# A ring of five split-weight buffers instead of four, with splits three steps ahead in block 0

**Trace summary.** One profiled execution on the slowest core, in us unless ns is written; L12 is line 12 of the kernel. 1 busy time (PEld: TensorE's weight loads), 2 busy tenths in 40 slices (PEclk: granted clock), 3 DMA queues, 4 the chain that ended last, 5 costly groups with the idle time before them and its releaser, 6 DMA issues.

```text
span 1096.8 us, 24215 instructions
## 1 busy us (share of the span) xinstructions
PE 1048.2 (96%) x10096; PEld 847.0 (77%) x10096; DVE 670.8 (61%) x1580; ACT 445.8 (41%) x662; POOL 74.7 (7%) x38
## 2 busy tenths in 40 slices
PE   7188999999999999999999999999999999999998
PEld 5176677788788888778888778888868888888887
DVE  7856699544678744568735559844468754444433
ACT  4323664543354532355442345342335352223332
POOL 4011100342000010000010000010000000000000
PEclk9699999999999999999999999999999999999999
DMA  7006576765866644856544756554666564476673
GB/s 231 0 4 189 173 254 226 233 189 171 242 173 173 188 117 117 247 152 194 168 137 117 204 173 194 167 158 117 133 200 189 156 189 118 117 220 197 191 196 104
DMA packets 79564, 184.23 MB, mean 168 GB/s; under 512 B 9056, under 2 KB 26464, under 8 KB 79456
## 3 DMA queue, kind: packets, MB, share of 16 engines
q1 hardware_dynamic: 79456, 182.68, 57.9%
HBM read 152.76 MB, written 29.88 MB: 167 GB/s over the span
## 4 chain that ended last, share of the span: by engine, by line
PE 87%; DVE 8%; ACT 3%; issue 2%; DMA 0%; POOL 0%; ACTq 0%; SPq 0%; DVEq 0%
PE y_ps L1053 34%; PE h_ps L1037 34%; PE slot L892 3%; PE slot L997 3%; PE slot L957 2%; PE slot L977 2%; PE slot L1007 2%; PE slot L945 1%; PE slot L969 1%; ACT lanes L543 1%; DVE lanes L726 1%; PE y_ps L880 1%; DVE inv_lane L732 1%; DVE g_sb L799 1%; DVE gq L689 1%
## 5 line engine op out<-in xcount | busy, mean ns | idle before, releaser
L1037 PE MATMUL h_ps<-x_hi,w_hl 128*128 128x512 f32 x1152 | 362.7, 398 | 7.0 <-DVE w_hl L786 4.1
L1053 PE MATMUL y_ps<-g_hi,w_hl 128*128 128x512 f32 x1152 | 367.2, 400 | 0.0
L1037 PEld LDWEIGHTS h_ps<-x_hi,w_hl 128*128 128x128 f32 x1152 | 212.6, 189 | 61.6 <-issue 8.3
L1053 PEld LDWEIGHTS y_ps<-g_hi,w_hl 128*128 128x128 f32 x1152 | 211.4, 188 | 53.0 <-issue 6.0
L603 ACT CAST g_hi<-g_sb 128x512 fp32r<-128x512 f32 x192 | 119.2, 621 | 286.5 <-DVE g_sb L799 150.3
L1053 PE MATMUL y_ps<-g_lo,w_hl 128*128 128x512 f32 x576 | 226.1, 392 | 0.0
L1037 PE MATMUL h_ps<-x_lo,w_hl 128*128 128x512 f32 x576 | 223.4, 395 | 0.0
L813 DVE TENSOR_TENSOR g_lo<-g_sb,g_hi 128x512 fp32r<-128x512 f32 x192 | 132.8, 691 | 85.9 <-ACT g_hi L603 85.4
L1053 PEld LDWEIGHTS y_ps<-g_lo,w_hl 128*128 128x128 f32 x576 | 108.5, 188 | 24.4
L1037 PEld LDWEIGHTS h_ps<-x_lo,w_hl 128*128 128x128 f32 x576 | 108.6, 189 | 23.5
L804 DVE TENSOR_TENSOR g_sb<-h_ps,e_sb 128x512 f32<-128x512 f32 x96 | 66.2, 690 | 90.1 <-ACT e_sb L598 88.6
(11 more groups left out here) (100 smaller groups left out, 891.6 us busy)
## 6 DMA issues: line engine op xcount, KB each, us to landing
w_hl<-w_parts SPq DMA_DIRECT2D x320, 384.0 KB, 3.2
w_parts<-w_hl SPq DMA_DIRECT2D x32, 768.0 KB, 4.4
w_raw<-w_in SPq DMA_DIRECT2D x32, 192.0 KB, 4.4
w_raw<-w_out SPq DMA_DIRECT2D x32, 192.0 KB, 4.5
k_sb<-k_tok SPq DMA_DIRECT2D x6, 768.0 KB, 6.0
kq_t<-q_t SPq DMA_DIRECT2D x12, 384.0 KB, 6.6
v_sb<-v_tok SPq DMA_DIRECT2D x6, 768.0 KB, 7.8
y_out<-out_sb SPq DMA_DIRECT2D x18, 256.0 KB, 3.8
```

The source lines that it names most:

```text
L1037: last = nc.tensor.matmul(h_ps[s % 2][:], w_hl[:, 0, ring, w, c * P:(c + 1) * P], x[:, m, c, :], start=(c, n) == order[0], stop=(c, n) == ...
L1053: last = nc.tensor.matmul(y_ps[c][:], w_hl[:, 1, ring, w, cols], g[:, g_buffer(s), :], start=f == 0 and n == 0, stop=f == FC - 1 and n == 2)
```

**Timings so far.**

| | before |
|---|---|
| median of 3 runs | 1099.8 us (1099.21 to 1101.17) |
| profiled execution, its time | 1098.51 us |
| its span in the profile | 1096.8 us |
| TensorE matmul busy | 1048.2 us, 96% |
| TensorE weight load busy | 847.0 us, 77% |
| VectorE busy | 670.8 us, 61% |
| ScalarE busy | 445.8 us, 41% |
| GpSimd busy | 74.7 us, 7% |
| mean granted TensorE clock | 0.986 of full speed |

**Reference program.**

```python
k_n = k / (norm(k, axis=-1) + 1e-6)
for t in range(S):                       # S = 768
    y[:, :, t] = einsum('bhd,bhde->bhe', q[:, :, t], state)
    v_old = einsum('bhde,bhd->bhe', state, k_n[:, :, t])
    state += beta[:, :, t] * einsum('bhd,bhe->bhde', k_n[:, :, t], v[:, :, t] - v_old)
x = y as (3072 tokens, 384)
h = x @ w_in;   x = where(h > 0, h, exp(min(h, 0)) - 1) @ w_out
h = x @ w_in2;  x = (h * sigmoid(1.702 * h)) @ w_out2
```

**Modification.** The ring of split weights has five buffers instead of four, and in block 0 the split runs three steps ahead instead of two; three splits instead of two stand before block 0's attention, and the raw weights of step 2 are loaded before block 0's queries, betas and values instead of after them. As 32 steps don't divide by five, a step's buffer now depends on the block, and the semaphore counts are worked out by `ring_of` and `loads_to_ring`. The loads of block 1 also wait for the store of their own step. The squares of the keys lose their own tensor and lie in `out_sb`, the buffer of the output; from the fourth block's keys on, the squares wait until the output stored last has left it.

```diff
-RAW_RING, SPLIT_RING = 4, 4
-AHEAD = 2
+RAW_RING, SPLIT_RING = 4, 5
+AHEAD = 3
...
+def ring_of(s, it):
+    return (it * STEPS + s) % SPLIT_RING
+
+def loads_to_ring(s, it):
+    at = it * STEPS + s
+    return sum(n % SPLIT_RING == at % SPLIT_RING for n in range(STEPS, at + 1))
...
-        sq = sb("sq", [P, HEADS, D])
...
         out_sb = sb("out_sb", [P, DC, TOK])
+        sq = out_sb[:].rearrange("p c t -> p (c t)").rearrange("p (h d) -> p h d", d=D)
...
             def load_parts(which, s, it):
-                ring = s % SPLIT_RING
+                ring = ring_of(s, it)
...
-                if isinstance(it, int) and it == 1 and s < SPLIT_RING:
-                    sp.wait_ge(w_stored[ring], 16 * (STEPS // SPLIT_RING))
+                if it == 1 and s < SPLIT_RING:
+                    sp.wait_ge(w_stored[ring], 16 * ((STEPS - 1 - ring) // SPLIT_RING + 1))
+                if it == 1:
+                    sp.wait_ge(w_stored[s % SPLIT_RING], 16 * (s // SPLIT_RING + 1))
...
+                if it >= 3:
+                    act.wait_ge(out_done, CREDIT + (it - 2) * DC * 16)
-                nc.scalar.activation(sq[:], k_sb[:], ACT.Square).then_inc(sq_ready, 1)
+                nc.scalar.activation(sq, k_sb[:], ACT.Square).then_inc(sq_ready, 1)
...
             def first_product(s, it):
-                m, ring = s // FC, s % SPLIT_RING
+                m, ring = s // FC, ring_of(s, it)
...
-                    pe.wait_ge(w_parts_in[0][ring], (it - 1) * (STEPS // SPLIT_RING * 16) + (s // SPLIT_RING + 1) * 16)
+                    pe.wait_ge(w_parts_in[0][ring], 16 * loads_to_ring(s, it))
...
             def second_product(s, it):
-                f, ring = s % FC, s % SPLIT_RING
+                f, ring = s % FC, ring_of(s, it)
...
-                    pe.wait_ge(w_parts_in[1][ring], (it - 1) * (STEPS // SPLIT_RING * 16) + (s // SPLIT_RING + 1) * 16)
+                    pe.wait_ge(w_parts_in[1][ring], 16 * loads_to_ring(s, it))
```

More of the change, by code:

```diff
@@ L664, in norms @@
                     dve.wait_ge(sq_ready, it + 1)
-                    nc.vector.reduce_sum(n2[:], sq[:], axis=AX.X).then_inc(n2_ready, 1)
+                    nc.vector.reduce_sum(n2[:], sq, axis=AX.X).then_inc(n2_ready, 1)
                 if stage == "reciprocals":
```

**Outcome.** The edit hardly moved the run time (+0.28%).

| | before | changed |
|---|---|---|
| median of 7 runs | 1099.21 us | 1102.64 us |
| range | 1098.54 to 1101.17 | 1100.74 to 1105.03 |
| ratio | | 1.0028, 95% interval 1.0016 to 1.0040 |
| profiled execution, its time and span | 1098.51, 1096.8 us | 1102.64, 1100.9 us |
| mean granted clock of that execution | 0.986 | 0.984 |

The kernel became slower by 3.4 us. The forecast was 1095.0 us, 4.8 us less than the 1099.8 us it started from.

A forecast was written before the change was run, and what follows sets the result against it. Only block 0's split waits, 7.0 us of TensorE idling, were taken as winnable; gains of 1.5 + 1.8 + 1.2 + 0.8 = 5.3 us, less 0.5 us charged, gave 1095.0 us from 1099.8 us, range 1091.5 to 1098.7 us.

The forecast's parts named there:

- the third split's contention: Before block 0: two key multiplies took 3.83 us while GpSimd split; a third split may hold the next two likewise.
- Its case for "slower": Third split holds keys 1.9 us, VectorE's saturation swallows the rest, first steps lose 2 us: about 1102.5 us, chance 0.06.
- the 0.5 us charged for them: Before block 0: loss set against the gain for keys held by the third split, the third transpose leaving little room.
- 7.0 us of waits: Block 0: TensorE's idle time for splits, 4.1 us VectorE's and 2.9 us GpSimd's, nearly all to vanish by name.
- 1.5 from the stretch in which VectorE is saturated: Block 0, VectorE busy 19.08 of 20 us between 130 and 150 us: 1.5 us counted of 4.1 us waits.
- 0.8 from the first steps: First steps of block 0: 0.8 us won because one split has left the loop.
- 1.8 of wait: Block 0 near 198 us: the split, ScalarE's part then 2.73 us on GpSimd, is last; 1.8 us of wait won.
- 1.2 of slow products near 198 us: Block 0: nine products take 3.64 us at granted clock 0.91, 2.0 to 2.3 us elsewhere; 1.2 us won.
- The shared buffer: Squares of the keys sharing a buffer: should cost nothing.

**Why the prediction was wrong.**

**The main cause of the slower time is a load that the longer lead wants one step earlier and that is issued no earlier.** There are four buffers for raw weights, and the sync queue asks for those of step s+4 during step s. With a lead of two they were split in step s+2, with a lead of three in step s+1. In the first steps that one step isn't enough. The raw weights of step 4 stand in the queue's program behind the queries', betas' and values' loads of the next block's attention, which wait some 70 us for the end of block 0's attention; the queries and values alone are 1.5 MB. In the kernel before, this load was issued at 92.3 us and landed 8.4 us later, 5.6 us ahead of its split. In the changed kernel it was issued at 94.4 us, took 8.5 us, and ScalarE stood 2.5 us before the split, with the attention's copies behind it in its order. TensorE got the attention's next products (the gram products) 2.6 us later, and, after 4.9 us idle, ran them and the three behind them at a lower granted clock, 1.6 us longer. From step 1's activation on ScalarE to step 2's it took 10.04 us instead of 5.86.

Runs show it from both sides. With this one load issued before the attention's, the changed kernel took 1100.18 instead of 1102.64 us; with three such loads moved (and the third split put behind the keys, which by itself changed nothing: 1102.55 us) 1098.96 us. And the old kernel, lead of two and all, with its raw ring cut from four to three so that the same distance arises, took 1103.34 us against 1098.83 us. How much is the place in the queue's program, and how much the 1.5 MB just ahead, these runs don't separate; none had a fifth raw buffer. Nor do they show that the stall brings the lower clock: all three profiles with the stall have it, but so has one of the five without. The Trainium skill says in "DMA: Bandwidth & Descriptors", section "Two DMAs through the same engine are not ordered", that within one queue of one engine descriptors start in order, but need not finish writing in order. The trace shows no starts; of the loads issued from 90.8 to 94.4 us, this one, issued last, landed last, at 102.8 us.

**The step that failed first: what the lead costs was looked for only in the third split's contention.** The prediction counted the splits that TensorE waits for and took the split's own input as given. It had no term for the raw load at all, and waiting for it, with the slow products behind, cost 4.2 us in the profile (10.04 against 5.86 us) and 2.5 to 3.7 us in the medians. Its case for "slower" was the keys held by GpSimd, a saturated VectorE and slow first steps, at 1102.5 us. That this number came close is luck, for the mechanism was another: the four key multiplies did take 6.4 instead of 4.8 us, but in a run with the same slow keys the third group of key transposes on TensorE began at 17.08 us, as before the change (17.09). The keys' contention is real, but the multiplies were not what ended last, and the 0.5 us charged for them didn't show.

**The step that failed second: the size of the gain.** That 7.0 us of waits vanish by name was right; none was left. That not all comes back was right too. But the forecast counted 5.3 us: 1.5 from the stretch in which VectorE is saturated, 0.8 from the first steps, 1.8 of wait and 1.2 of slow products near 198 us. With the load in time, the stretch from the first gram products to block 1 is shorter by 1.2 us (one load moved) or 1.5 us (three moved), and that comes from the one place near 198 us. From step 21's activation on ScalarE to step 22's it is 7.0 us in the kernel before (204.75 to 211.74 us) and 5.2 us in the changed one (210.59 to 215.83); three profiles with a lead of two have 6.9 or 7.0 us, five with a lead of three 5.2 or 5.3 us.

Nothing came from the first steps or the saturated stretch: in the kernel before, VectorE's activations at 138.20 and 152.56 us are 14.4 us apart, in the kernel with one load moved (138.71 and 153.04) 14.3. There TensorE passes one late split, and its next products begin at 153.9 instead of 155.7 us, but by 187 us the lead over the old kernel is gone again, VectorE being busy 18.7 to 19.0 us of 20 through 150 to 190 us (changed kernel): as the trace reads, a product that comes earlier only waits longer for its activation (6.1 us of such waits in the place of 7.0 us for splits). The 1.2 us of slow products were not won but moved. The nine products that had waited for the split took 2.3 us instead of 3.64 us, but the next step's nine took 3.63 us instead of 2.22 us; before these TensorE now idles 2.4 to 2.5 us for VectorE, whose input ScalarE makes behind two copies of 2 us for the attention.

**Why not even the 1 to 2 us show in the medians.** With the load in time the three kernels of lead three took 1098.6 to 1100.2 us, each with an interval that holds no change. Their runs are of two groups. At a mean granted clock of 0.987 or 0.988 the one with three loads moved took 1096.6 to 1097.5 us, against a median of 1099.1 us of the old kernel at that clock. But 19 of 33 runs with the lead of three were at 0.984, against 6 of 43 of the old kernel at 0.984 or below and 1 of 11 with five buffers and a lead of two. The lower clock has no one place: in one profile at 0.984 it is 0.77 from 80 to 95 us, before the first step, where the old kernel's profile has 0.93; in another it is 0.89 there, and the gram products run slow instead (2.06 us), with no load waited for. That the lower clock is why these medians stay at the old one is read from the groups; why the lead brings it oftener is open. Taking the third split out of the start didn't end it (5 of 11 runs still at 0.984).

**The shared buffer: right.** With five buffers and the squares in the output's buffer, but a lead of two, the kernel took 1099.55 us, ratio 0.9999 (0.9990 to 1.0008).

**What to carry to other kernels.**

When a stage is moved ahead, follow its inputs back too: a ring between load and stage gives as many steps of slack as it has buffers less the lead, so one more step of lead without one more raw buffer takes a step from the load. Look at the first steps on their own, where the load stands behind other large loads in its queue, because the median landing time doesn't hold there; and look at what the queue itself waits for before it, because a load whose buffer is free goes out no sooner than the one ahead of it in the program. A wait that vanishes from the list is not yet time won: here 7.0 us vanished and 1.2 to 1.5 us came back, VectorE being busy about 95% of the stretch.

**What the runs showed of the hardware.**

Runs of one kernel lay further apart, by granted clock, than the change's gain: with three loads moved, 1096.6 to 1097.5 us at a mean of 0.987 or 0.988 and 1099.0 to 1100.8 us at 0.984. In one profile TensorE ran at half speed, 1.2 GHz, from 16 to 18 us, after waits of 0.4 and 1.4 us for the keys; in another with the same keys it waited once, 1.0 us, and stayed at 2.4 GHz. The Trainium skill ("TensorE: Matmul & The Clock Gate", section "What's actually happening") says that the clock follows how busy TensorE has lately been. These two profiles agree: from 12 to 14 us TensorE was busy 1.1 of 2 us in the first and 1.9 in the second.

Where a stall comes with a lower clock, its loss is more than the stall: in the changed kernel, after 4.9 us idle, the eight gram products took 2.08 instead of 1.13 us and the three behind them 1.50 instead of 0.89 us. But idle time alone doesn't tell: after 2.2 us idle the same eight took 1.13 us in one kernel's profile and 2.06 us in another's.
